# Attention's weighted sums: turned back by transposing DMAs of 16-bit planes instead of by TensorE

**Profile.** How to read it: one execution, slowest core, us unless ns; L and a number is a source line. 1 busy time by engine, 2 the same in 40 slices (tenths; PEclk the granted TensorE clock), 3 DMA queues, 4 the chain that set the end, 5 groups by cost and what they waited for, 6 DMA issues and landing times.

```text
span 661.8 us, 12959 instructions
## 1 busy us (share of the span) xinstructions
PE 651.8 (98%) x4228; PEld 609.8 (92%) x4228; DVE 468.5 (71%) x819; ACT 417.0 (63%) x881; POOL 286.2 (43%) x340
## 2 busy tenths in 40 slices
PE   8999999999999999999999999999999999999997
PEld 7899999999999998989999899999999999999986
DVE  7899999999999987864444766444443478867565
ACT  6788888888888787754444364355443447556554
POOL 5456666555566344165555455777754100000000
PEclk9899999999999999999999999999999999999999
DMA  5566444556653321012222222222211212221422
GB/s 159 135 164 154 127 123 122 129 145 148 144 137 102 93 93 65 1 49 64 63 66 77 68 73 82 62 71 64 64 65 33 58 55 65 65 65 64 128 80 95
DMA packets 36238, 59.85 MB, mean 90 GB/s; under 512 B 7968, under 2 KB 14336, under 8 KB 36192
## 3 DMA queue, kind: packets, MB, share of 16 engines
q1 hardware_dynamic: 35968, 59.03, 31.9%
q10 hardware_dynamic: 224, 0.23, 0.1%
HBM read 36.72 MB, written 4.62 MB: 62 GB/s over the span
## 4 chain that ended last, share of the span: by engine, by line
PE 93%; DVE 3%; issue 1%; ACT 1%; POOL 0%; ACTq 0%; DVEq 0%
PE psum L1702 19%; PE psum L1672 16%; PE psum L1634 11%; PE psum L1560 10%; PE psum L1720 10%; PE psum L1594 10%; PE psum L1572 9%; PE psum L1535 3%; PE psum L1742 2%; PE psum L1605 2%; DVE x L1364 1%; DVE probs_T_lo L1172 1%; PE psum L1766 0%; DVE neg_max L1161 0%; PE psum L1547 0%
## 5 line engine op out<-in xcount | busy, mean ns | idle before, releaser
L1172 DVE TENSOR_TENSOR probs_T_lo<-psum,probs_T_hi 128x384 fp32r<-128x384 f32 x192 | 97.6, 550 | 5.7 <-ACT probs_T_hi L787 5.5
L1161 DVE TENSOR_REDUCE neg_max<-psum 128x1 f32<-128x768 f32 x96 | 91.4, 953 | 10.4 <-PE psum L1560 7.4
L777 ACT ACTIVATE probs<-psum,neg_max 128x768 f32<-128x768 f32 x96 | 87.6, 913 | 4.9 <-DVE neg_max L1161 4.3
L1572 PE MATMUL psum<-identity,probs 128*128 128x128 f32 x576 | 80.2, 275 | 0.9 <-DVE probs_T_lo L1172 0.8
L1594 PE MATMUL psum<-probs_T_hi,v_parts 128*128 128x256 f32 x288 | 79.2, 305 | 0.0
L1594 PE MATMUL psum<-probs_T_lo,v_parts 128*128 128x256 f32 x288 | 72.3, 280 | 0.0
L1560 PE MATMUL psum<-k_A,q_A 128*128 128x512 f32 x192 | 70.4, 369 | 1.2 <-ACT probs L777 0.5
L1572 PEld LDWEIGHTS psum<-identity,probs 128*128 128x128 f32 x576 | 66.2, 142 | 2.0 <-issue 1.5
L698 POOL TENSOR_TENSOR k_B<-rawB,q_B 128x512 fp32r<-128x512 f32 x32 | 41.6, 1300 | 60.2 <-ACT q_B L858 60.2
L1560 PE MATMUL psum<-k_B,q_B 80*128 80x512 f32 x192 | 61.2, 342 | 0.2 <-DVE k_B L1272 0.2
L787 ACT CAST probs_T_hi<-psum 128x384 fp32r<-128x384 f32 x96 | 46.0, 479 | 23.2 <-PE psum L1572 22.2
(11 more groups left out here) (229 smaller groups left out, 1867.0 us busy)
## 6 DMA issues: line engine op xcount, KB each, us to landing
rawB<-in_moe_w_ch SPq DMA_DIRECT2D x32, 256.0 KB, 2.6
k_A<-qk_hi SPq DMA_DIRECT2D x30, 192.0 KB, 4.3
rawA<-in_moe_w_ch SPq DMA_DIRECT2D x16, 256.0 KB, 3.1
qk_raw<-in_moe_w_ch SPq DMA_DIRECT2D x16, 256.0 KB, 3.2
rawA<-in_moe_w_in SPq DMA_DIRECT2D x16, 256.0 KB, 3.0
rawB<-in_moe_w_out SPq DMA_DIRECT2D x16, 256.0 KB, 2.6
qk_raw<-in_q SPq DMA_DIRECT2D x16, 192.0 KB, 3.2
v_raw<-in_v SPq DMA_DIRECT2D x16, 192.0 KB, 2.4
```

Of the source, the lines that this page charges most:

```text
L777: nc.scalar.activation(probs[s][:], psum[:, s * 2 * BANK:s * 2 * BANK + S], ACT.Exp, bias=neg_max[:, i % 4:i % 4 + 1], scale=1.0, accum_ou ...
L1161: nc.vector.tensor_reduce(neg_max[:, i % 4:i % 4 + 1], psum[:, s:s + S], AX.X, ALU.max, negate=True).then_inc(maxed, 1)
L1172: nc.vector.tensor_tensor(lo[:, t0:t1, cols], bank(b, (t1 - t0) * P).rearrange("p (t n) -> p t n", n=P), hi[:, t0:t1, cols].bitcast(F32), ...
L1572: last = nc.tensor.transpose(psum[:, at:at + P], probs[i % 2][:, t * P:(t + 1) * P], identity[:])
```

**Old kernel.**

| | us |
|---|---|
| median of 3 runs | 663.54 (663.23 to 664.33) |
| the profiled execution: its time / its span | 663.63 / 661.8 |
| TensorE busy (matmul) | 651.8 (98%) |
| VectorE busy | 468.5 (71%) |
| ScalarE busy | 417.0 (63%) |
| GpSimd busy | 286.2 (43%) |

**Task.**

```python
# attention: q and k are given to the nearest of 16 centroids, scores count inside a cluster alone
scores = np.where(q_assign[..., :, None] == k_assign[..., None, :], scale * q @ k.T, -1e9)
attn = np.exp(scores - scores.max(-1))
attn = attn / (attn.sum(-1) + 1e-9)
x = attn @ v                                   # the heads side by side: (2, 768, 512)
u = x + (x.T @ U @ V).T                        # the mix
x = u + np.maximum(u @ w_ch1, 0) @ w_ch2
h = np.maximum(x @ w_in, 0)
conv = sum(conv_w[k] * shifted(h, k) for k in range(3))
out = (h * sigmoid(conv)) @ w_out
```

**Modification.** ScalarE now takes the turned sums out of PSUM as two planes of 16-bit halves of the f32 words. SyncE turns both planes with one transposing DMA (128 x 512 elements of 16 bits), and GpSimd joins the halves to f32 words, adds the two parts and multiplies by the inverse of the sums. TensorE's 96 transposes and VectorE's 48 additions are gone; TensorE waits for ScalarE's copy, where it waited for VectorE's addition, before it writes a bank again. In GpSimd's order the second and third pair of a head are finished during the choice of clusters of a later head, and SyncE issues the third transposing DMA of a head between the store of cluster rows and their loads. The planes lie in tiles that attention doesn't use. Here is the diff without the declarations of semaphores and smaller hunks of the same kind:

```diff
@@ -118,11 +119,10 @@
         probs_T_hi = [sb(f"probs_T_hi{i}", [P, NT, PAIR], F32R) for i in range(2)]
         probs_T_lo = [sb(f"probs_T_lo{i}", [P, NT, PAIR], F32R) for i in range(2)]
         v_parts = [sb(f"v_parts{i}", [P, NT, 2, D], F32R) for i in range(2)]
-        weighted_T = sb("weighted_T", [P, PAIR])
         row_sum = [sb(f"row_sum{i}", [P, NT]) for i in range(2)]
         guarded = sb("guarded", [P, NT])
         inv_sum = [sb(f"inv_sum{i}", [P, NT]) for i in range(2)]
-        both_parts = [sb(f"both_parts{i}", [P, 2, D]) for i in range(2)]
+        both_parts = sb("both_parts", [P, 2, D])
         x = sb("x", [P, B, NT, DM])
 
         R3, NX = 3 * R, B * KT
...
@@ -195,6 +195,10 @@
         conv_mid, conv_left = probs
         conv_all = sb("conv_all", [P, S])
         gate = sb("gate", [P, S])
+        planes = [gate[:, i * PAIR:(i + 1) * PAIR].bitcast(U16).rearrange("p (h n) -> p h n", h=2) for i in range(2)]
+        turned_planes = [conv_all[:, i * PAIR:(i + 1) * PAIR].bitcast(U16).rearrange("p (h t n) -> p h t n", h=2, t=2)
+                         for i in range(2)]
+        joined_parts = conv_all[:, 2 * PAIR:3 * PAIR].rearrange("p (t n) -> p t n", t=2)
         gated = qk_scaled
         kept = [gate[:, 0:HALF], gate[:, HALF:S], conv_all[:, 0:HALF]]
         joined = [conv_all[:, HALF:S], gated[:, 0:HALF], gated[:, HALF:S]]
...
@@ -424,6 +429,19 @@
             def load_v(h, par):
                 sp.dma_start(v_raw[par][:], v_heads[h]).then_inc(v_loaded[par], 16)
 
+            def turn_planes(g, par, m):
+
+                c = NT // 2 * par + m
+                r = NT * g + c
+                sp.wait_ge(weighted_out, r + 1)
+                sp.sem_inc(passed_sp, 1)
+                if not (isinstance(r, int) and r < 2):
+                    sp.wait_ge(planes_joined, r - 1)
+                sp.sem_inc(passed_sp, 1)
+                sp.dma_start(turned_planes[c % 2].rearrange("p h t n -> p (h t) n"),
+                             planes[c % 2].rearrange("p h n -> p (h n)"), transpose=True
+                             ).then_inc(planes_turned[c % 2], 16)
+
             def head(g, par, first=False, last=False):
 
                 h = 2 * g + par
...
@@ -443,9 +461,14 @@
                     sp.wait_ge(scores, NT * (h - 1))
                 for dst, src in (*high_parts(par), *low_rows(par)):
                     sp.dma_start(dst.bitcast(F32), src.bitcast(F32)).then_inc(parts_moved[par], 16)
+                if not first:
+                    turn_planes(g - 1, par, 0)
+                    turn_planes(g - 1, par, 1)
 
                 sp.wait_ge(clusters_out, h + 1)
                 sp.dma_start(cluster_dram[par], cluster_T[:].bitcast(F32)).then_inc(clusters_stored, 16)
+                if not first:
+                    turn_planes(g - 1, par, 2)
                 sp.wait_ge(clusters_stored, 16 * h)
                 for i, dst in enumerate((q_B[par], k_B[par])):
                     sp.dma_start(dst[D:D + C, :].bitcast(F32).rearrange("c (t n) -> c t n", t=NT),
...
@@ -469,7 +492,9 @@
             sp.dma_start(U_turn[:, :, P:P + R], U.rearrange("(t p) r -> p t r", p=P)).then_inc(mix_loaded, 16)
             for i in range(3):
                 sp.dma_start(V_raw[i * R:(i + 1) * R, :], V).then_inc(mix_loaded, 16)
-            with sp.Fori(1, NH // 2 - 1) as g:
+            head(1, 0)
+            head(1, 1)
+            with sp.Fori(2, NH // 2 - 1) as g:
                 head(g, 0)
                 head(g, 1)
             head(NH // 2 - 1, 0, last=True)
...
@@ -516,6 +541,9 @@
             load_B(0)
             load_B(1)
             load_pair(1)
+            for par in range(2):
+                for m in range(NT // 2):
+                    turn_planes(NH // 2 - 1, par, m)
             for q in range(1, NQ):
                 if q + 1 < NQ:
                     load_pair(q + 1)
...
@@ -571,11 +599,13 @@
                 pool.tensor_tensor(qk_lo[par][:], qk_scaled[:], qk_hi[par][:].bitcast(F32),
                                    ALU.subtract).then_inc(qk_split, 1)
 
-            def choose(h):
+            def choose(h, between=None):
 
                 pool.wait_ge(best_marked, h + 1)
                 pool.tensor_tensor(rank_of[:], is_best[:],
                                    descending[:].unsqueeze(1).broadcast_to([P, QK, C]), ALU.mult).then_inc(ranked, 1)
+                if between:
+                    between()
                 pool.wait_ge(rank_chosen, h + 1)
                 pool.tensor_tensor(behind[:], rank_of[:], best_rank[:].unsqueeze(2).broadcast_to([P, QK, C]),
                                    ALU.subtract).then_inc(clusters, 1)
...
@@ -588,15 +618,20 @@
                 pool.tensor_scalar(cluster_rows[:, 1, :, :], of[:, 1, :, :], 0.0, None,
                                    ALU.is_equal).then_inc(clusters, 1)
 
-            def normalize(g, par, b, m):
-
-                h = 2 * g + par
-                r = NT // 2 * h + m
-                pool.wait_ge(parts_added, r + 1)
+            def finish(g, par, b, m):
+
+                h, c = 2 * g + par, NT // 2 * par + m
+                r = NT * g + c
+                pool.wait_ge(planes_turned[c % 2], 16 * (NT // 2 * g + c // 2 + 1))
                 pool.wait_ge(sums_guarded, 2 * h + 2)
                 pool.sem_inc(passed_pool, 1)
-                pool.tensor_tensor(x[:, b, 2 * m:2 * m + 2, bass.ds((h - b * H) * D, D)],
-                                   both_parts[(NT // 2 * par + m) % 2][:],
+                pool.tensor_copy(conv_all[:, 2 * PAIR:3 * PAIR].bitcast(U16).rearrange("p (t n h) -> p t n h", t=2, h=2),
+                                 turned_planes[c % 2].rearrange("p h t n -> p t n h")).then_inc(planes_joined, 1)
+                pool.wait_ge(planes_joined, r + 1)
+                pool.tensor_tensor(both_parts[:], joined_parts[:, :, 0:D], joined_parts[:, :, D:P], ALU.add
+                                   ).then_inc(parts_added, 1)
+                pool.wait_ge(parts_added, r + 1)
+                pool.tensor_tensor(x[:, b, 2 * m:2 * m + 2, bass.ds((h - b * H) * D, D)], both_parts[:],
                                    inv_sum[par][:, 2 * m:2 * m + 2].unsqueeze(2).broadcast_to([P, 2, D]),
                                    ALU.mult).then_inc(pair_done, 1)
 
...
@@ -611,23 +646,24 @@
                 pool.tensor_tensor(v_parts[par][:, :, 1, :], v_raw[par][:], v_parts[par][:, :, 0, :].bitcast(F32),
                                    ALU.subtract).then_inc(v_split, 1)
 
-            def pair_of_heads(g, b, last=False):
-                choose(2 * g)
-                normalize(g - 1, 0, b, 0)
+            def finish_rest(g, par, b):
+                finish(g, par, b, 1)
+                finish(g, par, b, 2)
+
+            def pair_of_heads(g, b, b_ahead, last=False):
+
+                choose(2 * g, between=None if b_ahead is None else lambda: finish_rest(g - 2, 1, b_ahead))
+                finish(g - 1, 0, b, 0)
                 low_qk(g, 1)
                 if not last:
                     scale_qk(g + 1, 0)
-                normalize(g - 1, 0, b, 1)
                 split_v(g, 0)
-                normalize(g - 1, 0, b, 2)
-                choose(2 * g + 1)
-                normalize(g - 1, 1, b, 0)
+                choose(2 * g + 1, between=lambda: finish_rest(g - 1, 0, b))
+                finish(g - 1, 1, b, 0)
                 if not last:
                     low_qk(g + 1, 0)
                     scale_qk(g + 1, 1)
-                normalize(g - 1, 1, b, 1)
                 split_v(g, 1)
-                normalize(g - 1, 1, b, 2)
 
             pool.wait_ge(scale_set, 2)
             pool.wait_ge(const_mem, 10)
...
@@ -643,10 +679,13 @@
             split_v(0, 0)
             split_v(0, 1)
             scale_qk(1, 1)
-            for first, end, b in ((1, H // 2 + 1, 0), (H // 2 + 1, NH // 2 - 1, 1)):
-                with pool.Fori(first, end) as g:
-                    pair_of_heads(g, b)
-            pair_of_heads(NH // 2 - 1, B - 1, last=True)
+            pair_of_heads(1, 0, None)
+            with pool.Fori(2, H // 2 + 1) as g:
+                pair_of_heads(g, 0, 0)
+            pair_of_heads(H // 2 + 1, 1, 0)
+            with pool.Fori(H // 2 + 2, NH // 2 - 1) as g:
+                pair_of_heads(g, 1, 1)
+            pair_of_heads(NH // 2 - 1, 1, 1, last=True)
 
 
             def low_A(q, k):
...
@@ -716,19 +755,21 @@
                     else:
                         low_A(q, k)
 
+            last_pair = NH // 2 - 1
+            finish_rest(last_pair - 1, 1, B - 1)
             sum_first()
             for m in range(NT // 2):
-                normalize(NH // 2 - 1, 0, B - 1, m)
+                finish(last_pair, 0, B - 1, m)
             for i in range(len(FIRST_BLOCKS)):
                 first_high_A(i)
             for i in range(len(FIRST_BLOCKS)):
                 first_low_A(i)
             prepare(0, range(2))
             low_B(0)
-            normalize(NH // 2 - 1, 1, B - 1, 0)
```

(59 more changed lines are left out.)

**Outcome.** Change in run time: +7.7%.

The changed kernel takes 715.06 us (713.18 to 716.60), the kernel before 663.62 us beside it: 1.0768 times, 95% interval 1.0743 to 1.0792, 51.4 us slower. The profiled execution has a span of 714.6 us.

A forecast was written before the change was run, and what follows sets the result against it. The prediction took TensorE to bound the attention stage; 10.6 us saved on turns, less 3 us for later cluster rows and 1.5 us at the end, gave 6 us gained: 657.0 us, between 651 and 686.

The forecast's parts named there:

- TensorE saves 0.22 us with each turn, 10.6 us in all.: Attention on TensorE: 48 turns back taken off it, each costing about 0.22 us, together 10.6 us gained.
- What is added runs beside TensorE; GpSimd's joins fit into its wait for the best rank.: GpSimd in attention: two joins with additions and products, estimated at 4 us, about fill its 3.60 us wait.
- The cluster rows come a little later, 0.2 us in each of 14 heads, 3 us.: SyncE's third transposing DMA between cluster store and loads delays TensorE's scores about 0.2 us a head, 3 us lost.
- The margin of 0.9 us: Slack between the last cluster load's landing (issued 156.71, about 1.9 us) and TensorE's need of it at 159.47.
- The strongest way to the other side: each transposing DMA holds SyncE for 2 us, the cluster rows come late, 676 us.: SyncE held 2 us or more per DMA; rows 1.5 us late, 0.8 us lost per head, about 676 us; slower 0.40.
- 1.5 us at the end of attention.: End of attention: the last turn gets longer by a DMA, with 1.5 us allowed for TensorE's waiting.
- The three terms: Attention: 10.6 us gained from turns, 3 us lost to late cluster rows, 1.5 us lost at attention's end.

**Why the prediction was wrong.**

The forecast was 657 us, between 651 and 686; measured were 715.06 us, 51.4 us more than before. The main cause: the transposing DMAs stand in SyncE's in-order queue among the DMAs that prepare the next heads, and GpSimd, in order too, waits for them ahead of the splits that SyncE's next DMAs need. SyncE and GpSimd make a closed loop of about 18.3 us, and the heads follow it at 18.67 us instead of at TensorE's 14.63. With GpSimd's wait for the DMAs alone taken away the kernel took 684.8 us (one execution) instead of 715.1: 30 us.

Behind the loop stands a second limit, SyncE's issue time. The DMAs alone, waited for by nobody, made the kernel before take 679.6 us instead of 663.2; plain copies of as many bytes in their place, with 0.48 us of issue instead of 1.2 us, took 665.2 us, not clearly more than before. The two are not terms of one sum. While the loop holds the heads back, TensorE waits for late cluster rows only once between 60 and 260 us, 0.6 us; with GpSimd's wait taken away it does so twelve times, 8.0 us in all. ScalarE's copies that wait for a free plane are in the traces too, but what they cost was not measured alone.

- *TensorE saves 0.22 us with each turn, 10.6 us in all.* The price of a turn was right: with no turn in between, the second score matmul follows the first by 0.23 us, where it followed the turn's start by 0.46. But the saving counts only while TensorE sets the period. It no longer did, and none of the runs with transposing DMAs showed the 10 us. With these DMAs at the same better places the changed kernel took 682.7 us, and the kernel before, which still turns back and waits for none of them, 677.1. What used up the 10 us and 5.5 us more there, the added work of ScalarE and GpSimd or their new waits, stays open.
- *What is added runs beside TensorE; GpSimd's joins fit into its wait for the best rank.* This is the step that failed. The sizes were fine: two joins with their additions and products were put at 4 us and took 3.5 (a join 0.66, an addition 0.46, a product 0.40 us), and 1.47 us of the wait were left over. But only two of a head's three joins stand in that wait. The first stands ahead of the splits of q, k and v, and behind a DMA that SyncE issues only after seven microseconds of other issues (177.82 to 184.83). The prediction put that join's wait at nothing: it added up GpSimd's work and did not ask what each place in its order waits for, nor whether that wait comes back to its own start. GpSimd waited for these DMAs for 30.5 us between 60 and 260 us. Two runs with this one loop opened, from SyncE's side (the first transposing DMA issued about 5 us earlier) and from GpSimd's side (the join behind the splits, and the third transposing DMA behind the cluster loads), took 690.7 and 690.9 us: 24 us back each.
- *The cluster rows come a little later, 0.2 us in each of 14 heads, 3 us.* In the changed kernel the loop hid this. Where the loop does not act, the place was right and the size was not. The margin of 0.9 us was a margin for one DMA, but a round of SyncE has three of 1.2 us, and two of them stand ahead of the store. The DMAs alone cost 16.5 us, 1.2 us a head; with all three moved to better places, and nobody waiting, still 13.5 us (677.1).
- *The strongest way to the other side: each transposing DMA holds SyncE for 2 us, the cluster rows come late, 676 us.* That was the right mechanism for the second limit. It came near the 679.6 us of the DMAs alone partly by luck, since SyncE was held for 1.2 us each time. It left out the loop through GpSimd, and so the range ended at 686.
- *1.5 us at the end of attention.* About right: TensorE waits once for the last product of GpSimd there, 1.86 us. (The three terms make 6.1 us and so 657.4 us; the forecast of 657.0 is a little below its own sum.)

The granted clock of TensorE, of which the forecast has no term, fell too, to 0.85 between 130 and 200 us: after idle times of 1.13 and 1.36 us, matmuls of 0.28 us took 0.41 us for some 6 us, at a granted clock of 0.50 (157 to 162.4 us), the lower of its two levels, 1.2 GHz. It was back at 0.98 when GpSimd's wait was taken away, so it goes with the waits. By the page TensorE is idle for 35.6 us of the span, against 10.0 before, and busy for 679.0 us, against 651.8, though 96 transposes are gone. So an estimate from these numbers puts about half of the loss into the waits themselves and the other half, net of the transposes saved, into matmuls that ran slower; what the clock cost was not measured apart.

**What to carry to other kernels.**

Before work is moved from the bound engine to idle ones, follow each new wait in the order of the engine that makes it, and look whether it leads back to itself: a loop through two in-order queues has a period of its own, and no busy share shows it. Where a queue also carries DMAs that the bound engine waits for, price a DMA that joins it by its issue time and not by its bytes alone: here 48 copies of 128 KB with 0.48 us of issue cost nothing clear, and 48 DMA groups of 16 KB with 2.5 us cost 51 us. And where a better order of issues does not bring the time back, add up a round of the queue: with the three DMAs in better places SyncE's issues still took 112 of the 170 us between 60 and 230 us, against 73 before. Last, a limit that is removed can uncover the next one, so that the costs of two limits, measured apart, are no sum.

**What the runs showed of the hardware.**

- A transposing DMA of 128 x 512 elements of 16 bits holds SyncE for 1.20 us in the median (1.19 to 1.80 us) and lands about 2.8 us after its issue; a plain copy of as many bytes holds it for 0.48 us and lands after 3.3 us. A small DMA of 16 partitions was not cheap either, 0.58 us, more than the copy of 128 partitions. The Trainium skill, page "DMA: Bandwidth & Descriptors", section "Issuing engines are not separate DMA queues", calls the time that the sequencer takes to start a DMA usually small relative to the DMA itself. For the plain copy that fits. For a transposing DMA it was 1.2 of 2.8 us, and it was this time that cost, so the measurement decides.
- The bytes did no clear harm at these places: with the plain copies the DMA engines' share rose from 0.57 to 0.66 between 130 and 200 us, and the heads kept their 14.63 us.
- Copies of 16-bit halves are cheap: 0.59 us on ScalarE for 512 of them from PSUM, against 0.37 us for 256 f32 words, and 0.66 us on GpSimd for the join of 512.
